# Pooled attention with a feed-forward stage: low parts subtracted on GpSimd, the first scores behind one third of the queries, the first hidden unit ahead of the last values

### What does this kernel compute?

```python
q_pool = q.reshape(B, H, S // 2, 2, D).mean(axis=3)
scores = scale * q_pool @ k.transpose(0, 1, 3, 2)
attn = np.exp(scores - scores.max(-1, keepdims=True))
attn = attn / (attn.sum(-1, keepdims=True) + 1e-9)
x = (attn @ v)            # heads side by side: 2304 tokens x 512
h = x @ w_in
sp = np.where(h > 20.0, h, np.log1p(np.exp(np.minimum(h, 20.0))))
out = (h * np.tanh(sp)) @ w_out
```

### Which lines change?

The subtractions that make the first low parts move from VectorE to GpSimd, behind the multiplication of the tile two steps back; the token pieces start one step earlier. The first tile's scores are issued after one third of the first pair's queries is transposed and copied; the other two thirds follow them. The next pair's first keys are transposed in steps 2, 3 and 4 of the first pair instead of 1, 2 and 4, its queries in 5, 6 and 7 instead of 3, 5 and 7. One 32 KB load of the first queries moves from ScalarE's queue to the head of SyncE's. The first hidden unit stands ahead of the values and transposes of step 144 instead of behind them; the second stands at the head of step 147 instead of the end of 146, which is the same place in TensorE's order.

```diff
@@ schedule
+    FIRST_QUERIES = {0: 1, 2: 2, 6: 3}
     K_AT = [1, 2, 4]
     Q_AT = [3, 5, 7]
+    FIRST_K_AT = [2, 3, 4]
+    FIRST_Q_AT = [5, 6, 7]
...
-        if step % 9 in K_AT:
-            return "keys", 3 * p + K_AT.index(step % 9)
-        if step % 9 in Q_AT:
-            return "queries", 3 * p + Q_AT.index(step % 9)
+        k_at, q_at = (K_AT, Q_AT) if step >= 9 else (FIRST_K_AT, FIRST_Q_AT)
+        if step % 9 in k_at:
+            return "keys", 3 * p + k_at.index(step % 9)
+        if step % 9 in q_at:
+            return "queries", 3 * p + q_at.index(step % 9)
...
-        HIDDEN_AT = [N_TILES, N_TILES + 2]
+        HIDDEN_AT = [N_TILES, N_TILES + 3]
...
-        X_AT = [N_TILES - 8 + n for n in range(8)]
+        X_AT = [N_TILES - 9 + n for n in range(8)]
@@ loads: load_q_pair is split into load_q_main and load_q_tail(p, h)
+            load_q_tail(sp, 0, 0)
             load_k(0, (0,))
...
-            load_q_pair(act, 0)
+            load_q_main(act, 0)
+            load_q_tail(act, 0, 1)
             load_k_half(act, 0, 1)
@@ GpSimd: first_x_lo_part and first_w_in_lo_part move here from VectorE
+            def first_x_lo_part(n):
+                a, cols = x_piece(n)
+                pool.wait_ge(x_hi_done, n + 1)
+                pool.tensor_tensor(x_lo[:, a, cols], xT[:, a, cols], x_hi[:, a, cols].bitcast(F32),
+                                  ALU.subtract).then_inc(x_lo_done, 1)
+
+            def first_w_in_lo_part(i):
+                n, a = w_piece(i)
+                pool.wait_ge(w_in_hi_done, i + 1)
+                pool.tensor_tensor(w_in_lo[:, n, a], w_in_raw[:, n, a], w_in_hi[n][:, a].bitcast(F32),
+                                  ALU.subtract).then_inc(w_in_lo_done, 1)
...
                 normalize(r)
+                if r + 2 in W_AT:
+                    first_w_in_lo_part(W_AT.index(r + 2))
+                if r + 2 in X_AT:
+                    first_x_lo_part(X_AT.index(r + 2))
@@ TensorE
                 if r % 9 == 0:
                     pe.wait_ge(k_done, 3 * (p + 1))
-                    pe.wait_ge(q_done, 3 * (p + 1))
+                if r % 9 in FIRST_QUERIES:
+                    pe.wait_ge(q_done, 3 * p + FIRST_QUERIES[r % 9])
...
-            for i in range(3):
+            turn_queries(0)
+            scores(0)
+            for i in range(1, 3):
                 turn_queries(i)
 
             for step in range(STEPS):
-                if step < N_TILES:
+                if 0 < step < N_TILES:
                     scores(step)
+                if step in HIDDEN_AT:
+                    hidden(HIDDEN_AT.index(step))
                 for u, j in visits(step):
                     values(u, j)
                 turn(step)
-                if step in HIDDEN_AT:
-                    hidden(HIDDEN_AT.index(step))
@@ ScalarE
-            for i in range(3):
-                keep_queries(i)
+            keep_queries(0)
...
                     exps(step, 0)
                     exps(step, 1)
+                if step == 0:
+                    keep_queries(1)
+                    keep_queries(2)
@@ VectorE
             def w_in_lo_part(n):
                 dve.wait_ge(w_in_hi_done, w_in_parts(n))
+                dve.wait_ge(w_in_lo_done, w_in_parts(n - 1))
...
             for step in range(STEPS):
-                if step - 1 in W_AT:
-                    first_w_in_lo_part(W_AT.index(step - 1))
-                if step - 1 in X_AT:
-                    first_x_lo_part(X_AT.index(step - 1))
```

More of the change, by code:

```diff
@@ L366, in load_k_half, with load_q_main, load_q_tail @@
             eng.dma_start(k_raw[rows, t:KB, 1, :], k_d[p, 0, rows, t:KB]).then_inc(k_loaded, 16)
-        def load_q_pair(eng, p):
+        def load_q_main(eng, p):
             eng.dma_start(q_raw[:].rearrange("p a i x d -> p a (i x d)"), q_main_d(p)).then_inc(q_loaded, 16)
-            for h in range(2):
-                eng.dma_start(q_tail[h * TAIL:(h + 1) * TAIL].rearrange("p x d -> p (x d)"),
-                              q_tail_d(p, h)).then_inc(q_loaded, 16)
+        def load_q_tail(eng, p, h):
+            eng.dma_start(q_tail[h * TAIL:(h + 1) * TAIL].rearrange("p x d -> p (x d)"),
+                          q_tail_d(p, h)).then_inc(q_loaded, 16)
         block = ctx.enter_context(nc.Block())
@@ L384, in load_q @@
                 wait(sp, q_summed, p)
-                load_q_pair(sp, p)
+                load_q_main(sp, p)
+                for h in range(2):
+                    load_q_tail(sp, p, h)
             def load_v(p):
@@ L859, in w_out_lo_part @@
                                   ALU.subtract).then_inc(w_out_lo_done, 1)
[L861 to L871, removed]
             def x_lo_part(c):
```

### What did one profiled run look like?

One profiled execution on the slowest core, in us unless ns is written; L12 is line 12 of the kernel. 1 busy time (PEld: TensorE's weight loads), 2 busy tenths in 40 slices (PEclk: granted clock), 3 DMA queues, 4 the chain that ended last, 5 costly groups with the idle time before them and its releaser, 6 DMA issues.

```text
span 877.9 us, 19365 instructions
## 1 busy us (share of the span) xinstructions
PE 852.1 (97%) x7406; PEld 610.4 (70%) x7406; DVE 454.1 (52%) x976; ACT 473.4 (54%) x1245; POOL 396.9 (45%) x484
## 2 busy tenths in 40 slices
PE   5899999999999999999999999999999999999998
PEld 3566656666666665555556688888888888888996
DVE  2777877778777877888783433311121112111210
ACT  4889988998899988888883421220012001200121
POOL 1889988898888988898784000000000000000000
PEclk8999999999999999999999999999999999999999
DMA  7922231222313232122100500010001000100011
GB/s 155 254 56 75 64 83 42 69 69 71 82 30 83 59 80 61 51 64 48 28 3 1 192 1 1 1 48 1 1 1 48 1 1 1 48 1 1 1 49 25
DMA packets 92315, 42.67 MB, mean 49 GB/s; under 512 B 77632, under 2 KB 83776, under 8 KB 92224
## 3 DMA queue, kind: packets, MB, share of 16 engines
q1 hardware_dynamic: 90576, 40.55, 17.7%
q10 hardware_dynamic: 1648, 0.89, 0.5%
HBM read 36.70 MB, written 4.72 MB: 47 GB/s over the span
## 4 chain that ended last, share of the span: by engine, by line
PE 91%; DVE 2%; ACT 2%; POOL 2%; issue 1%; DMA 1%; SPq 0%; ACTq 0%; POOLq 0%; DVEq 0%
PE o_ps L626 17%; PE s_ps L518 16%; PE ring L561 8%; PE s_ps L650 8%; PE s_ps L651 7%; PE s_ps L652 7%; PE ring L672 5%; PE ring L673 5%; PE ring L671 5%; PE ring L572 3%; PE o_ps L672 2%; PE o_ps L671 2%; PE o_ps L673 2%; PE ring L566 1%; ACT probs L718 1%
## 5 line engine op out<-in xcount | busy, mean ns | idle before, releaser
L464 POOL TENSOR_TENSOR probs<-probs,factor 128x1152 f32<-128x1152 f32 x144 | 303.6, 2108 | 11.3
L718 ACT ACTIVATE probs<-s_ps,neg_max 128x576 f32<-128x576 f32 x288 | 211.8, 744 | 41.5 <-DVE neg_max L831 39.0
L831 DVE TENSOR_REDUCE neg_max<-s_ps 128x1 f32<-128x576 f32 x288 | 205.4, 752 | 13.1 <-PE s_ps L518 11.6
L518 PE MATMUL s_ps<-kT,qT 64*128 64x288 f32 (+1 forms) x1280 | 187.5, 430 | 7.5 <-ACT probs L718 6.5
L773 ACT ACTIVATE t_sb<-s_ps 128x1024 f32<-128x1024 f32 x36 | 36.9, 1026 | 252.9 <-PE s_ps L652 252.9
L626 PE MATMUL o_ps<-pT,v 128*64 128x320 f32 (+1 forms) x1152 | 170.8, 418 | 2.5 <-ACT pT L734 2.1
L882 DVE CAST g_hi<-t_sb 128x1024 fp32r<-128x1024 f32 x36 | 25.0, 694 | 264.1 <-PE ring L673 261.7
L561 PEld LDWEIGHTS ring<-ident,probs 64*128 64x128 f32 x2304 | 109.5, 138 | 64.5 <-issue 60.6
L849 DVE COPY pT<-ring 128x512 f32<-128x512 f32 x144 | 99.5, 691 | 88.7 <-PE ring L561 87.2
L734 ACT ACTIVATE pT<-ring 128x512 f32<-128x512 f32 (+1 forms) x288 | 126.4, 440 | 27.8 <-PE ring L561 24.2
L626 PEld LDWEIGHTS o_ps<-pT,v 128*64 128x64 f32 x1152 | 70.6, 136 | 87.2 <-ACT pT L734 56.8
(11 more groups left out here) (56 smaller groups left out, 945.8 us busy)
## 6 DMA issues: line engine op xcount, KB each, us to landing
v<-in_v_dram SPq DMA_DIRECT2D x32, 288.0 KB, 3.9
q_raw<-in_q_dram SPq DMA_DIRECT2D x15, 512.0 KB, 3.5
k_raw<-in_k_dram SPq DMA_DIRECT2D x62, 80.0 KB, 2.5
w_in_raw<-in_moe_w_in_dram SPq DMA_DIRECT2D x8, 512.0 KB, 8.1
w_out_raw<-in_moe_w_out_dram SPq DMA_DIRECT2D x8, 512.0 KB, 5.8
out_dram<-o_sb SPq DMA_DIRECT2D x16, 256.0 KB, 2.3
k_raw<-in_k_dram SPq DMA_DIRECT2D x62, 64.0 KB, 2.5
q_tail<-in_q_dram SPq DMA_DIRECT2D x30, 32.0 KB, 3.3
```

Source lines behind the costliest of these rows:

```text
L464: pool.tensor_tensor(pieces, pieces, by, ALU.mult).then_inc(p_ready, 1)
L518: last = pe.matmul(dst, qT[p % 2][rows, q_cols(g, n)], kT[p % 2][rows, k_cols(g, half, j)], start=True, stop=True)
L718: act.activation(probs[r % N_P][:].rearrange("p (a c) -> p a c", a=2)[:, :, j * PW:(j + 1) * PW], scores_of(j), ACT.Exp, bias=neg_max[:, r ...
L831: dve.reduce_max(neg_max[:, r % N_S, j:j + 1], scores_of(j), axis=AX.XY, negate=True).then_inc(max_done, 1)
```

### What were the times without the change?

| | us |
|---|---|
| median of 3 runs | 879.75 |
| the profiled execution | 880.2 |
| its span in the trace | 877.9 |
| TensorE matmuls busy (PE) | 852.1 |
| ScalarE busy (ACT) | 473.4 |
| VectorE busy (DVE) | 454.1 |
| GpSimd busy (POOL) | 396.9 |
| TensorE busy from 140 to 260 us, of 120 | 119.86 |
| TensorE busy from 380 to 470 us, of 90 | 86.03 |

### What was predicted before the run?

The prediction took TensorE, without idle time over almost the whole attention stage, as the bound, so only its idle time at the start and near the end could be won: 879.75 - 1.5 - 2.2 + 0.3 = 876.35 us, range 873.8 to 879.2.

### What happened to the run time?

About level: a run takes 0.48% less time than it did.

The changed kernel takes 875.79 us (median of 5 runs, 874.67 to 877.52) against 879.75 us before. The ratio is 0.9952, with a 95% interval of 0.9936 to 0.9967, so it is faster by about 4 us. The profiled execution took 877.12 us, with a span of 875.3 us (877.9 before). It lies near the upper end of the five runs, so its trace shows only 2.6 us of the 4.

The account below looks back on a forecast made before the run.

Parts of the forecast that it names:

- the start: Start of the attention stage: first scores about 1.2 us earlier, a moved load perhaps 0.6 more; net -1.5 us.
- the low parts: Subtractions on VectorE, some stretched by GpSimd's multiplication, delay the maxima; TensorE waits 2.6 us before scores; moving them: -2.2 us.
- the first hidden unit: End of the scores: TensorE waits until about 465.3 us for the last token part, without values and transposes there; +0.3 us.
- GpSimd had room: GpSimd, tiles from 370 to 490 us: pieces of 0.5 to 0.7 us fit into its 19.2 us of waits for reciprocals.
- GpSimd falling behind: Token pieces: GpSimd about 0.5 us late a step over eight steps, holding sums and first hidden unit by 4 us; about 882.
- faster by over 0.2%: Whole kernel: outcome given chance 0.72, against 0.2 for within 0.2% and 0.08 for slower.

### Why was the prediction right, and its terms were not?

**The total was right; it was a sum of errors that cancelled.** The forecast was 876.4 us (873.8 to 879.2), faster; measured were 875.79 us. The sum had three terms: -1.5 us at the start, -2.2 us for the low parts, +0.3 us at the first hidden unit. In the two profiled executions they are +2.6, -6.3 and +1.1 us (a minus sign is time won), 2.6 us won in all; by the medians 4 us are won, and with the start's part alone in the kernel before the medians differ by 0. That the total fell inside the range was luck: one gain sized three times too small and one that did not last made up for each other. With the late loads moved ahead of w_in, so that the start's gain lasted, the kernel took 872.57 us, below the range of the forecast.

**The main cause is the subtractions taken off VectorE.** With them alone on GpSimd and all else as before, the kernel took 874.04 us against 879.66 (ratio 0.9939, interval 0.992 to 0.9958). Between tiles 105 and 143 of the 144, where they are made, a tile being one step of the attention, this kernel gains 6.3 us on the kernel before, by the starts of the exponentials in the traces, and so does the changed one.

**The low parts: the mechanism was right, the size was three times too small.** The forecast saw that some subtractions on VectorE were stretched to GpSimd's 2.1 us multiplication and held back the maxima. The trace of the kernel before bears it out:

```profile
349.53 2.11 POOL L464 TENSOR_TENSOR probs<-probs,factor 128x1152 f32<-128x1152 f32 x1
...
349.80 2.12 DVE L870 TENSOR_TENSOR w_in_lo<-w_in_raw,w_in_hi 128x256 fp32r<-128x256 f32 x1
```

The subtraction began 0.27 us after the multiplication and ended 0.28 us after it. Of the twelve, four were held so, taking 2.12, 0.73, 1.17 and 2.06 us instead of 0.41, 4.4 us too much (the one of 0.73 us by a sum of queries on GpSimd, the others by multiplications). With the subtractions taken away, the four tiles whose maxima stood behind these gained 4.8 us. The eight token pieces were never held, and their tiles gained 1.2 us. So most of the 6.3 us was the holding, and the ordinary 0.41 us of VectorE in that place cost too, about 0.15 us a token piece. Put behind the maxima but still on VectorE, all twelve w_in pieces were held (median 1.22 us, 10.9 us too much), yet the kernel took 878.12 us, 1.5 us less than before; so a held subtraction costs most ahead of the maxima, on the way from scores to exponentials. The Trainium skill says in "SBUF — State Buffer", section "SBUF: two separate sides", that the port pair which VectorE and GpSimd share is "an exclusive lock, not a bandwidth split"; this trace agrees, with the two ends 0.28 us apart.

The sizing failed because it counted the idle time of TensorE from 370 to 490 us, 2.6 us before the scores. That window left out the first held piece, at 349.8 us, and with it 1.9 us of the 6.3. And an engine's idle rows are the wrong measure of a loss here: inside the window the change gained 4.4 us where these rows showed 2.6. From 345 to 440 us TensorE's idle time fell by 3.4 us (3.7 to 0.3), while the tiles gained 5.0; the busy time of a matmul fell too, from 82 to 79 ns, so part of the loss stood in what counts as busy. The pace of the stage shows nearly all of it. From tile 87 to 105 two pairs took 338.33 - 282.69 = 55.64 us; four pairs' worth of tiles, 105 to 141, would take 111.3 us and took 117.9. Those 6.6 us were to be read in the trace of before, and 6.0 of them were gained.

**GpSimd had room, as forecast.** The pieces took 0.73 us there instead of the forecast 0.5 to 0.7, and were paid for out of its waits for reciprocals, which fell from 19.2 to 7.1 us from 370 to 490 us. GpSimd falling behind, the strongest way to a slower kernel, did not happen.

**The start: right for nine tiles, then wrong.** The forecast took it that what is won at the start lasts to the end, because TensorE is never idle in between. The first scores do begin 1.6 us earlier, and tile 9 is 2.6 us ahead; what brought the other 1.0 us stays open. But a load sets a date: the third pair's queries, queued behind 4 MB of w_in, were there only between 39.7 and 40.5 us in all six traces with that order of loads. GpSimd waits for them, 0.9 us before and 3.2 us after. The wait reaches TensorE, which is busy for only 1.6 of the 4 us from 41 to 45, and the lead is gone at tile 10. Then its clock falls from 2.4 to 1.2 GHz; two tiles later the kernel is 2.66 us behind. All three traces with the new start and the old order of loads show this second low stretch, the other five do not. With the start alone the kernel took 879.68 us against 879.66. With these loads ahead of w_in in the changed kernel it took 872.57 us, and tile 12 was 3.3 us ahead of before; the same order in the kernel before gave 879.34 us against 880.39. The wait was in the trace of before, as 0.89 us ahead of GpSimd's sum at 40.37 us, and the forecast's sum has no term for it.

The Trainium skill, in "TensorE: Matmul & The Clock Gate", section "The HAM clock gate", says that a block sets the array's clock by how busy TensorE has recently been. The traces agree: the clock fell in the changed kernel, where TensorE had been busy for 1.6 us from 41 to 45, and stayed up in the kernel before, where it was busy for all 4.0 of them.

**The first hidden unit: the direction was right, +0.3 us was +1.1.** The forecast named the wait for the last token part, until 465.3 us or 1.4 us after the exponentials' end at 463.94; it came to 2.2 us of idle TensorE. It took from the trace of before that GpSimd's last multiplication ahead of that part ends 0.1 us after the exponentials (464.02 and 463.94); in the changed kernel it ended 1.3 us after them (461.60 and 460.26), since the exponentials came earlier by more than GpSimd did. Together TensorE's waits around the hidden units are 3.0 us with the unit ahead (2.2 and 0.8) and 1.8 with it behind, since there the wait is only for ScalarE's copies, and the values and transposes fill the rest. In the two traces with the unit ahead 1.1 us are lost after the last scores against the kernel before; in the five other traces with it behind, whichever engine makes the low parts, nothing is; with the unit alone put back the changed kernel took 874.88 us, and its lead at the last scores (3.53 us) stayed to the end (3.6).

**The chances.** The likeliest outcome, faster by over 0.2% (0.72), came true, but the range came out right for the wrong reasons.

### What carries over to other kernels?

Judge what an extra piece of work costs by the pace of its stage (time per tile against the same tiles earlier), not by the idle rows of the busiest engine: here these showed 2.6 us where 6.3 were to be won. A gain at the start of a pipeline lasts only if no load further on is just in time; look along the trace for the first wait on a transfer, here 0.9 us at 40 us, and ask what it becomes when all else comes earlier, and what bulk load stands ahead of it in its queue. Keep two-input VectorE work off the path from scores to exponentials while GpSimd runs long instructions, and move it to GpSimd if that has slack.

### What was not expected of the hardware?

A wait of some 3 us early in the stage could cost about as much again: with TensorE busy for only 1.6 us from 41 to 45, and its longest stop 2.67 us, the granted clock fell to its lower level, and 38 matmuls were done in 4 us where 67 had been. How long the low level lasted differed between traces with the same start (0.50 from 48 to 52 us in the changed kernel, 0.87 with the start alone), and with it the loss: between tiles 10 and 12 it was 2.8 and 1.3 us. A VectorE subtraction of 0.41 us took up to 2.25 us beside a GpSimd multiplication, and was not held when it began ahead of it (the eight token pieces before, each about 0.5 us ahead: 404 to 406 ns).
